# Attention: softmax reciprocals written sixteen times to memory and read back by one DMA

**Trace summary.** How to read it: one execution, slowest core, us unless ns; L and a number is a source line. 1 busy time by engine, 2 the same in 40 slices (tenths; PEclk the granted TensorE clock), 3 DMA queues, 4 the chain that set the end, 5 groups by cost and what they waited for, 6 DMA issues and landing times.

```text
span 1040.9 us, 15315 instructions
## 1 busy us (share of the span) xinstructions
PE 967.0 (93%) x5346; PEld 797.8 (77%) x5346; DVE 475.1 (46%) x859; ACT 371.5 (36%) x801; POOL 338.2 (32%) x246
## 2 busy tenths in 40 slices
PE   8888887888887699999999999999999999999998
PEld 6676665667665568898888888888888888888886
DVE  6566555557655532333333332423333364444442
ACT  6676565657665431111111111111111143333332
POOL 5444333545333039050050050050166632221110
PEclk9899889899989899999999999999999999999999
DMA  3443345334343220101001010010021001001001
GB/s 106 91 79 74 75 75 105 78 72 78 76 75 93 84 73 0 61 1 61 0 5 57 0 59 4 1 40 0 0 70 51 0 1 31 20 20 29 22 20 41
DMA packets 36290, 47.62 MB, mean 46 GB/s; under 512 B 7952, under 2 KB 22688, under 8 KB 36256
## 3 DMA queue, kind: packets, MB, share of 16 engines
q1 hardware_dynamic: 36112, 47.02, 19.5%
q10 hardware_dynamic: 144, 0.15, 0.1%
HBM read 33.02 MB, written 4.79 MB: 36 GB/s over the span
## 4 chain that ended last, share of the span: by engine, by line
PE 73%; DMA 15%; issue 4%; DVE 3%; ACT 2%; SPq 1%; POOL 0%; DVEq 0%; ACTq 0%; POOLq 0%
PE ps L1141 28%; PE ps L1185 14%; DMA rrep<-inverses 13%; PE ps L1248 9%; PE ps L1223 8%; PE ps L1123 7%; PE ps L1081 3%; PE ps L1105 2%; DMA inverses<-rinv_t 2%; PE ps L1233 1%; DVE nmax L885 1%; ACT prob L731 1%; SPq L510 1%; DVE x_hi L917 1%; DMA cos_k<-in_cos 0%
## 5 line engine op out<-in xcount | busy, mean ns | idle before, releaser
L1141 PE MATMUL ps<-x_hi,w_hi 128*128 128x512 f32 (+1 forms) x480 | 177.0, 369 | 0.0
L1141 PE MATMUL ps<-x_lo,w_hi 128*128 128x512 f32 (+1 forms) x480 | 176.7, 368 | 0.0
L1141 PE MATMUL ps<-x_hi,w_lo 128*128 128x512 f32 (+1 forms) x480 | 176.6, 368 | 0.0
L1123 PE MATMUL ps<-pT,v_sb 128*64 128x320 f32 (+1 forms) x512 | 91.4, 511 | 62.1 <-DVE x_hi L917 62.1
L949 DVE TENSOR_TENSOR hid<-ps,sig 128x512 f32<-128x512 f32 (+1 forms) x60 | 38.3, 638 | 240.7 <-PE ps L1141 214.5
L763 ACT ACTIVATE sig<-ps 128x512 f32<-128x512 f32 (+1 forms) x60 | 33.3, 555 | 299.6 <-PE ps L1141 299.6
L885 DVE TENSOR_REDUCE nmax<-ps 128x1 f32<-128x576 f32 x144 | 107.0, 753 | 60.4 <-PE ps L1081 60.3
L1081 PE MATMUL ps<-kT,qT 128*128 128x288 f32 x640 | 121.0, 315 | 3.5 <-ACT prob L731 2.7
L731 ACT ACTIVATE prob<-ps,nmax 128x576 f32<-128x576 f32 x128 | 94.7, 740 | 69.4 <-DVE nmax L885 68.5
L1123 PEld LDWEIGHTS ps<-pT,v_sb 128*64 128x64 f32 x512 | 44.4, 165 | 95.4 <-issue 85.5
L633 POOL TENSOR_SCALAR w_hi<-raw_w 128x1024 fp32r<-128x1024 f32 x15 | 41.3, 2774 | 215.5 <-PE ps L1185 215.4
(11 more groups left out here) (117 smaller groups left out, 1659.8 us busy)
## 6 DMA issues: line engine op xcount, KB each, us to landing
kT<-kT SPq DMA_DIRECT2D x30, 304.0 KB, 8.3
raw_k<-in_k SPq DMA_DIRECT2D x16, 288.0 KB, 9.9
raw_q<-in_q SPq DMA_DIRECT2D x16, 288.0 KB, 9.3
out_y<-y_sb SPq DMA_DIRECT2D x36, 128.0 KB, 2.3
v_sb<-in_v SPq DMA_DIRECT2D x64, 64.0 KB, 2.3
rrep<-inverses SPq DMA_DIRECT2D x16, 256.0 KB
raw_w<-in_moe_w_gate SPq DMA_DIRECT2D x6, 512.0 KB, 3.7
raw_w<-in_moe_w_val SPq DMA_DIRECT2D x6, 512.0 KB, 4.7
```

What stands on the lines that cost most here:

```text
L1123: last = nc.tensor.matmul(o_ps[rows[h], 0:b - a], w, x, start=m < 2, stop=m >= len(todo) - 2)
L1141: last = nc.tensor.matmul(in_parts(gv_ps[f][n][:, 0:size(c)], c), w, x, start=m == 0, stop=m == len(todo) - 1)
```

**Starting point.**

| what | value |
|---|---|
| median of 3 runs | 1044.61 us (1039.94 to 1046.19) |
| profiled execution | 1042.76 us, span 1040.9 us |
| mean granted clock of TensorE | 0.966 of full speed |
| TensorE / VectorE / ScalarE / GpSimd busy, whole span | 967.0 / 475.1 / 371.5 / 338.2 us |
| share of the chain that ended last: DMA `rrep<-inverses` | 13% |
| time from one pair's `rrep` read to the next, 8 pairs from 148.97 to 327.74 us | 22.3 us |
| stretch 280.30 to 304.00 us (23.70 us): TensorE / VectorE / ScalarE / GpSimd busy | 19.53 / 13.51 / 14.11 / 10.48 us |
| issue of one `rrep` read on SyncE, median of 32 | 544 ns |

**Task.**

```python
B, H, S, D = 4, 8, 576, 64
scores = scale * np.matmul(q_rot, k_rot.transpose(0, 1, 3, 2))
scores = scores - np.max(scores, axis=-1, keepdims=True)
attn = np.exp(scores)
attn = attn / (np.sum(attn, axis=-1, keepdims=True) + 1e-09)
attn_out = np.matmul(attn, v)      # then transposed to (B*S, H*D)
x = _moe_ref(attn_out, ...)        # (sigmoid(x @ w_gate) * (x @ w_val)) @ w_out
return _moe2_ref(x, ...)
```

**Patch.** The internal DRAM tensor becomes 16 rows with a stride of 17 * 1024 elements. Rows 0 to 7 hold the 576 reciprocals of the first head, eight times the same; rows 8 to 15 those of the second. Four DMAs per pair write them (main queries and tail queries of each head), where one wrote nine rows. One DMA reads them back, with the sixteen rows as its outer dimension, each row to eight partitions; before, two DMAs read, each with the two heads as the outer dimension and a broadcast to 64 partitions. The waits' counts follow.

```diff
-        inverses = nc.dram_tensor("inverses", (SLOTS, P), F32, kind="Internal").ap()
+        COPIES = 8
+        inverses = nc.dram_tensor("inverses", (2 * COPIES, 17 * 1024), F32, kind="Internal").ap()
...
                 sp.wait_ge(tr_out[bank], before + 1)
-                sp.dma_start(inverses, rinv_t[:]).then_inc(inverses_out, 16)
+                for h in range(2):
+                    dst = inverses[h * COPIES:(h + 1) * COPIES, 0:MAIN].rearrange("c (t n) -> t c n", t=MT)
+                    src = rinv_t[h * MT:(h + 1) * MT, :].unsqueeze(1).broadcast_to([MT, COPIES, P])
+                    sp.dma_start(dst, src).then_inc(inverses_out, 16)
+                    src = rinv_t[2 * MT:SLOTS, h * TAIL:(h + 1) * TAIL].unsqueeze(1).broadcast_to([1, COPIES, TAIL])
+                    sp.dma_start(inverses[h * COPIES:(h + 1) * COPIES, MAIN:S], src).then_inc(inverses_out, 16)
...
-                sp.wait_ge(inverses_out, num(p) * 16 + 16)
-                main = inverses[0:2 * MT, :].rearrange("(h t) n -> h (t n)", h=2)
-                tails = inverses[2 * MT:SLOTS, :].rearrange("o (h n) -> (o h) n", h=2)
-                for src, a, b in ((main, 0, MAIN), (tails, MAIN, S)):
-                    sp.dma_start(rrep[:, a:b], src.unsqueeze(1).broadcast_to([2, D, b - a])).then_inc(rrep_in, 16)
+                sp.wait_ge(inverses_out, num(p) * 64 + 64)
+                src = inverses[:, 0:S].unsqueeze(1).broadcast_to([2 * COPIES, P // (2 * COPIES), S])
+                sp.dma_start(rrep[:], src).then_inc(rrep_in, 16)
...
-                dve.wait_ge(rrep_in, num(p) * 32 + 32)
+                dve.wait_ge(rrep_in, num(p) * 16 + 16)
```

**Outcome.** New time over old: 0.9175, so faster.

The changed kernel takes 957.56 us (median of 8 runs, 957.0 to 961.32), against 1045.31 us before in the same comparison: a ratio of 0.9175, 95% interval 0.9155 to 0.9194. The profiled execution has a span of 956.1 us, 84.8 us less than before.

A forecast was written before the change was run, and what follows sets the result against it. The prediction took TensorE to be held once per attention pair by the reciprocals' write and read-back. Less wait and half-clock work, minus VectorE and ScalarE holding TensorE, left about 5 us times 16 pairs: 80 off 1044.6; 966 us predicted, 944 to 1000.

The forecast's parts named there:

- The wait nearly vanishes: TensorE's wait ahead of the second PV product: about 3.5 of the 3.9 us per pair goes.
- Half-clock work given back: The PV product after the idle time, 5.60 us against 2.91 at full clock: 1.5 to 2.5 us per pair regained.
- From the write's start to the row's landing: Path of the reciprocals through memory: 11.4 us before, about 2.0 + 1.3 + 0.6 + 3.0 = 6.9 us after.
- TensorE has other work for 8.2 us after the write's start: TensorE reaches the second PV product 8.2 us after the write's start, so the wait nearly vanishes.
- VectorE and ScalarE begin to hold TensorE: Busy about 13.5 us per pair, they hold TensorE as pairs shrink towards 17 us: half to one us off.
- The way to the slower side: Replicated writes, up to 32 small packets on one engine, take over 8 us: about 1075 us; slower given 0.03.
- two engines at work: During the wait for the reciprocals, DMA share 0.12: 2 of 16 engines at 33 GB/s, from outer dimension two.

**Why the prediction was right.**

The prediction gave 966 us, 944 to 1000, and the kernel took 957.56 us. The main cause is the outermost dimension of the source of the DMA that reads the reciprocals back. Before, it was two, and 288 KB landed in 8.3 to 10.0 us per pair of heads, at a DMA share of two engines in sixteen where nothing else ran, while TensorE ran out of work for 62.1 us in all. With the sixteen rows it is sixteen, the read lands in 3.8 us, and TensorE waits 0.9 us in all. Two further kernels show that it is this dimension. With one copy in memory and reads whose outer dimension is 64 the time was 957.62 us, the same as with the copies. With the sixteen rows and a read whose outer dimension is two it was 1082.22 us. The sixteen-fold write does nothing by itself: it is one way to have such an outer dimension, and it puts 2 us on the path from the sums to the replicated row.

The terms of the sum, one by one:

- *The wait nearly vanishes, 3.5 of 3.9 us per pair.* The wait fell from 62.1 to 0.9 us, 3.8 us for each of 16 pairs. All idle time of TensorE, span less busy, fell from 73.9 to 12.8 us, by 61.1 us.
- *Half-clock work given back, 1.5 to 2.5 us per pair.* TensorE's busy time fell from 967.0 to 943.3 us for the same matmuls, 1.5 us per pair, the low end, with the mean granted clock up from 0.966 to 0.998. The two terms make up the 84.8 us by which the span fell.
- *From the write's start to the row's landing 11.4 us before, 6.9 us after.* In a pair of the kernel after it was 7.1 us (234.81 to 241.92). Within that, it took 3.4 us until the read could go out, where 3.3 had been given; the read's issue and landing had been put at 0.6 and 3.0 us and took 3.8 us together.
- *TensorE has other work for 8.2 us after the write's start.* It reached the second product 8.3 us after it (234.81 to 243.08), so a path of 7.1 us is hidden.
- *VectorE and ScalarE begin to hold TensorE, half to one microsecond per pair.* This term was mis-sized: it is nearly nothing. In the stretch from 104 to 267.6 us TensorE was busy for 163.06 of 163.60 us, with ScalarE at 136.64 and VectorE at 131.56 us. A pair takes 16.8 us (243.08 to 259.87 from one second PV product to the next), where "towards 17 us" had been said. The term had been worth 8 to 16 us, and most of the 8 us between forecast and time is that; the clock's part at the low end took some of it back.
- *The way to the slower side: small packets of the copies collect on one engine and the write takes over 8 us.* From the write's start to the read's issue it was 3.4 us. It does cost when the read stays slow: with sixteen rows and the outer dimension left at two the kernel was 3.7% slower than before.

The 80 us that the terms add up to give 964.6 us when taken off 1044.6; the 966 us of the forecast stands 1.4 us above its own sum.

The Trainium skill, "DMA: Bandwidth & Descriptors", in the part on why a DMA increments its semaphore by 16, says that a DMA takes the largest number of engines up to sixteen that divides the slowest dimension (not counting those of size one) of both its access patterns. The traces agree: a share of 0.13 (two sixteenths) with two, 0.23 to 0.26 with four while it ran alone, and near 1 with sixteen, where other loads are in the figure too.

TensorE bounds attention now, which is also why the kernel with one copy and a shorter write is no faster: both spans are 956.1 us.

One thing that the prediction left out is how much of the old landing came from other transfers. It read the wait as two engines at work, from one microsecond with a share of 0.12. In the same wait the share stood at 0.14 in the next microsecond and then at 1.10, with other loads in the figure:

```profile
289.00:290.00 1.00, 0.00 (x0) 0.00 (x0) 0.00 (x0) 0.01 (x1) 0.00 (x0) 1.00 0.14 47
290.00:291.00 1.00, 0.00 (x0) 0.00 (x0) 0.00 (x0) 0.00 (x0) 0.00 (x0) 1.00 1.10 350
```

SyncE issues the loads of later pairs right behind the read. When the kernel before held them back until the read had landed, the landing fell from a median of 9.4 to 8.0 us and the kernel took 999.5 us, 4.2% less than before, with the read on two engines all the same. So contention was a part, and two engines the larger one: 8.0 us against 3.8 us with sixteen engines and the other transfers present.

**What to carry to other kernels.**

When a small transfer takes long at a DMA share of an eighth or a quarter, look at the outermost dimension of both sides of it before its bytes: a broadcast with the small dimension outside can be split into one DMA per row, with the partitions outside, at no cost in copies. Look at more than one stretch of the wait, as other transfers can hide that share. Ask of every wait how much other work the main engine has until then (here 8.2 us for TensorE, from the start of the write): once the path is shorter than that, making it shorter still is worth nothing. And where one transfer gates the main engine, try issuing the bulk loads behind it only once it has landed. Here that moved a part of the wait to those loads: TensorE then waited 16 us for the rotated queries, and the kernel was still 4.2% faster.

**What the runs showed of the hardware.**

Transfers issued later on the same queue slow an earlier one: with the read on four engines it landed in 7.2 to 8.1 us with the loads behind it and in 5.3 to 6.2 us with them held back; on two engines in 8.3 to 10.0 us and 7.6 to 8.3 us. Whether this happens in the engines or at the memory was not tried. In their best microsecond the reads alone moved about 25 GB/s per engine (51 GB/s at a share of 0.13, two engines; 99 GB/s at 0.26, four).

A slow transfer on few engines goes with slow loads behind it. The load of the keys `raw_k`, issued next after the read, landed in a median of 9.9 us in the kernel before and 3.8 us in the kernel after. With four rows in memory (two copies per head, the read on four engines) it was 7.8 us, and 3.2 us where the kernel before held it back until the read had landed. That it waits for the engines of the read fits these numbers but was not tried by itself.

```profile
raw_k<-in_k SPq DMA_DIRECT2D x16, 288.0 KB, 9.9
raw_k<-in_k SPq DMA_DIRECT2D x16, 288.0 KB, 3.8
```

An idle time of TensorE costs clock only sometimes, and its length alone does not tell when. In the kernel with these four rows, 3.91 us of idle time ahead of the second product were followed by full clock (2.37 us for the first 16 matmuls of the product), and 3.94 us by half clock (4.53 us; 2.4 and 1.2 GHz):

```profile
172.44 2.37 PE L1127 MATMUL ps<-pT,v_sb 128*64 128x320 f32 x16 [3.91 <-DVE x_hi L921]
233.69 4.53 PE L1127 MATMUL ps<-pT,v_sb 128*64 128x320 f32 x16 [3.94 <-DVE x_hi L921]
```

In the kernel before with the loads held back, idle times of 1.68 and 0.77 us, with about 7 us of work between them, left the clock at 1.00. In the changed kernel two idle times closer together did not: after 1.67 and 0.33 us, with 0.8 us of work between them, the clock fell to 0.50.

```profile
277.18 0.80 PE L1085 MATMUL ps<-kT,qT 128*128 128x288 f32 x4 [1.67 <-ACT prob L735]
278.31 3.92 PE L1127 MATMUL ps<-pT,v_sb 128*64 128x320 f32 x16 [0.33 <-DVE x_hi L921]
```

So it is not shown whether the total of the idle time or its cut into two kept the clock up.
